# Seven slots of 120 rows, x first in the queue, shared folds, and three products of zeros on TensorE

**Trace summary.** One profiled execution on the slowest core, in us unless ns is written; L12 is line 12 of the kernel. 1 busy time (PEld: TensorE's weight loads), 2 busy tenths in 40 slices (PEclk: granted clock), 3 DMA queues, 4 the chain that ended last, 5 costly groups with the idle time before them and its releaser, 6 DMA issues.

```text
span 866.2 us, 11289 instructions
## 1 busy us (share of the span) xinstructions
PE 854.1 (99%) x3912; PEld 704.5 (81%) x3912; DVE 435.1 (50%) x660; ACT 435.4 (50%) x474; POOL 558.1 (64%) x321
## 2 busy tenths in 40 slices
PE   6999999999999999999999999999999999999998
PEld 6578878778888888878888887877888888888886
DVE  5375445455555455445545554545545545455552
ACT  2474554554554554555545446455455445545543
POOL 1169978845566996956555897875555555566563
PEclk9999999999999999999999999999999999999999
DMA  9651120030015103012005212003000101000101
GB/s 272 209 143 55 37 89 6 1 121 25 1 51 131 37 19 93 1 50 73 25 0 140 61 37 81 14 0 121 26 1 26 60 0 45 2 1 11 39 1 49
DMA packets 27410, 46.66 MB, mean 54 GB/s; under 512 B 4900, under 2 KB 15880, under 8 KB 27364
## 3 DMA queue, kind: packets, MB, share of 16 engines
q1 hardware_dynamic: 27365, 46.01, 17.7%
HBM read 27.34 MB, written 18.66 MB: 53 GB/s over the span
## 4 chain that ended last, share of the span: by engine, by line
PE 96%; DVE 2%; issue 1%; DMA 0%; ACT 0%; DVEq 0%; ACTq 0%
PE acc L485 20%; PE acc L491 20%; PE acc L487 20%; PE ring L454 10%; PE ring L455 10%; PE ring L456 10%; PE ring L416 2%; PE ring L449 2%; PE acc L505 1%; PE ring L431 1%; PE ring L432 1%; DMA xin<-x_dev 0%; PE ring L531 0%; DVE wo_lo L693 0%; DVE base L708 0%
## 5 line engine op out<-in xcount | busy, mean ns | idle before, releaser
L360 POOL TENSOR_TENSOR g_lo<-g,g_hi 128x1024 fp32r<-128x1024 f32 (+1 forms) x192 | 454.4, 2367 | 271.9 <-ACT g_hi L610 271.8
L608 ACT ACTIVATE g<-h 128x1024 f32<-128x1024 f32 (+1 forms) x192 | 200.5, 1044 | 384.9 <-DVE h L713 384.7
L708 DVE SCALAR_TENSOR_TENSOR base<-u_mid,e_mid,ring 128x512 f32<-128x512 f32 (+1 forms) x192 | 141.3, 736 | 321.2 <-PE ring L456 321.2
L491 PE MATMUL acc<-g_lo,wo_hi 128*128 128x512 f32 (+1 forms) x768 | 297.2, 387 | 0.0
L485 PE MATMUL acc<-g_hi,wo_hi 128*128 128x512 f32 (+1 forms) x768 | 297.1, 387 | 0.0
L487 PE MATMUL acc<-g_hi,wo_lo 128*128 128x512 f32 (+1 forms) x768 | 297.0, 387 | 0.0
L610 ACT ACTIVATE g_hi<-h 128x1024 fp32r<-128x1024 f32 (+1 forms) x192 | 197.1, 1027 | 0.0
L491 PEld LDWEIGHTS acc<-g_lo,wo_hi 128*128 128x128 f32 x768 | 144.5, 188 | 28.2
L485 PEld LDWEIGHTS acc<-g_hi,wo_hi 128*128 128x128 f32 x768 | 144.7, 188 | 27.8
L487 PEld LDWEIGHTS acc<-g_hi,wo_lo 128*128 128x128 f32 x768 | 144.3, 188 | 27.8
L712 DVE TENSOR_TENSOR h<-base,ring 128x512 f32<-128x512 f32 (+1 forms) x192 | 130.0, 677 | 19.4
(11 more groups left out here) (50 smaller groups left out, 471.8 us busy)
## 6 DMA issues: line engine op xcount, KB each, us to landing
xin<-x_dev SPq DMA_DIRECT2D x28, 384.0 KB, 5.0
out_t<-out_sb SPq DMA_DIRECT2D x32, 256.0 KB, 2.2
a_in<-a_scr SPq DMA_DIRECT2D x48, 128.0 KB, 2.3
a_scr<-a_out SPq DMA_DIRECT2D x12, 384.0 KB, 3.0
out_t<-out_sb SPq DMA_DIRECT2D x16, 241.0 KB, 3.6
win<-w_in SPq DMA_DIRECT2D x4, 512.0 KB, 5.9
wout<-w_out SPq DMA_DIRECT2D x2, 1024.0 KB, 6.9
u_mid<-mid_rows SPq DMA_DIRECT2D x8, 256.0 KB, 3.9
```

The source lines that it names most:

```text
L360: nc.gpsimd.tensor_tensor(g_lo[r % LAG][:, :, 0:WIDTH[j]], g[:, r % 2, :, 0:WIDTH[j]], g_hi[r % LAG][:, :, 0:WIDTH[j]].bitcast(f32), ALU.s ...
L491: last = nc.tensor.matmul(acc[:, a, 0:WIDTH[j]], wo_hi[:, f, w], g_lo[r % LAG][:, s, 0:WIDTH[j]], start=False, stop=f == FB - 1)
L608: nc.scalar.activation(g[:, r % 2, :, 0:WIDTH[j]], h[:, r % 2, :, 0:WIDTH[j]], ACT.Silu)
L708: nc.vector.scalar_tensor_tensor(base[:, r % 2, w], u_mid[j][:, :], e_mid[:, f:f + 1], ring[:, half, 0, w], ALU.mult, ALU.add).then_inc(ba ...
```

**Timings so far.**

- time, median of 3 (lowest to highest): 867.45 us (867.05 to 868.24)
- the profiled execution's own time: 867.98 us
- span of the profile: 866.2 us
- PE, PEld busy: 854.1, 704.5 us (99%, 81% of the span)
- DVE, ACT, POOL busy: 435.1, 435.4, 558.1 us
- share of PE in the chain that ended last: 96%

**Computes.**

```python
X = np.fft.fft(x, axis=1)                       # x: 4 x 3008 x 256, f32
x = np.fft.fft(X, axis=2).real.astype(np.float32).reshape(12032, 256)
h = x @ w_in                                    # 256 x 2048
g = h * (1.0 / (1.0 + np.exp(-h)))
return (g @ w_out).astype(np.float32)           # 2048 x 256
```

**Patch.**

- Slots: seven of 120 rows (5 x 24) in place of four of 120 and four of 96 rows; the extra rows of the mid point and their zeros go, the table has 8 x 120 columns per row in place of 6 x 96, and the second part of the first transform covers three slots.
- First batch: slots are folded and multiplied in groups of 2, 2, 2 and 1; two groups are folded on TensorE by accumulation, two by VectorE. The second x load comes ahead of the table.
- Queue: x, then the middle column's inputs, `fold`, all of `w_in`, and only then the stores of the first transform; half of `w_out` ahead of the read of `a_in`.
- Middle column: one product with `dft64` and one with an identity replace 24 narrow products; its row of the odd weights is no longer cleared by GpSimd but has a table in which it fits.
- Weights: six of the eight banks are transformed ahead of the first unit, as before, in an order shared by TensorE, ScalarE and VectorE; the splits of `w_out` come one unit later.
- Three products of 512 columns on zeros are put ahead of the first transform.

The core of the diff; unchanged in it are the loop over the units and the layers' products.

```diff
-GROUPS, SLOTS = 4, 8
-ROWS1 = K1 * GROUPS
-ROWS0 = ROWS1 + K1
+GROUPS, SLOTS = 5, 7
+ROWS = K1 * GROUPS
+N2_ROWS = GROUPS * SLOTS
 XBUF = 4
+PARTS = [(0, 4), (4, SLOTS)]
+FIRST_GROUPS = [(0, 2), (2, 4), (4, 6), (6, 7)]
+FOLDED_BY_PE = 2
+WEIGHTS = [(odd, q) for odd in (1, 0) for q in range(4)]
+EARLY_WEIGHTS = 6
+WARM_UP = 3
...
-DFT47_AFTER = [18, 19, 30, 31]
+DFT47_AFTER = [18, 19, 28, 29]
...
             def load_x(b, c):
-                if not isinstance(b, int) or b or c >= XBUF:
+                if c >= XBUF:
                     sp.wait_ge(xs_ready, b * SLOTS + c - XBUF + 1)
-                n = ROWS0 if c == 0 else ROWS1
-                sp.dma_start(xin[0:n, c % XBUF], x[b, c, 0:n]).then_inc(x_loaded[c % XBUF], 16)
...
-            def store_um(slot, w):
-                half, _, read, _ = ring_slot(slot)
+            def store_um():
+                half, _, read, _ = ring_slot(UM_SLOT)
                 sp.wait_ge(freed[half], read)
-                sp.dma_start(mid_rows[:, w], um[:, w]).then_inc(um_stored, 16)
+                sp.dma_start(mid_rows.rearrange("b m n -> (b m) n"), um[:, :]).then_inc(um_stored, 16)
+            def store_w_mid():
+                sp.wait_ge(mid_row_ready, 4)
+                sp.dma_start(w_mid.rearrange("(a n) -> a n", a=1),
+                             mid_row[:, :, :].rearrange("a q n -> a (q n)")).then_inc(mid_row_stored, 16)
+            def load_e_mid():
+                sp.wait_ge(mid_row_stored, 16)
+                sp.dma_start(e_mid[:, :], w_mid.rearrange("(f p) -> p f", p=P),
+                             allow_slow_non_contiguous=True).then_inc(e_mid_loaded, 16)
...
             load_x(0, 0)
+            load_x(0, 1)
             sp.dma_start(dft47[:, :, :], dft47_t).then_inc(dft47_loaded, 16)
-            for c in range(1, SLOTS):
+            for c in range(2, SLOTS):
                 load_x(0, c)
-            sp.dma_start(fold[:, :, :, :], fold_t).then_inc(fold_loaded, 16)
             sp.dma_start(xm[:, :, :, :], x_mid).then_inc(xm_loaded, 16)
             sp.dma_start(mid47[:, :, :, :], mid47_t).then_inc(mid47_loaded, 16)
-            load_win(0)
-            store_a_first(0)
+            sp.dma_start(fold[:, :, :, :], fold_t).then_inc(fold_loaded, 16)
+            for q in range(4):
+                load_win(q)
             sp.dma_start(dft64[:, :, :], dft64_t).then_inc(dft64_loaded, 16)
-            load_win(1)
-            store_a_first(2)
-            load_win(2)
-            store_a_first(4)
-            load_win(3)
-            store_a_first(6)
+            sp.dma_start(ident[:, :], ident_t).then_inc(ident_loaded, 16)
+            for i in range(len(FIRST_GROUPS)):
+                store_a_first(i)
+            load_wout(0)
             load_a(0, 0)
-            sp.wait_ge(mid_row_ready, 4)
-            sp.dma_start(w_mid.rearrange("(a n) -> a n", a=1),
-                         mid_row[:, :, :].rearrange("a q n -> a (q n)")).then_inc(mid_row_stored, 16)
-            sp.wait_ge(mid_row_stored, 16)
-            sp.dma_start(e_mid[:, :], w_mid.rearrange("(f p) -> p f", p=P),
-                         allow_slow_non_contiguous=True).then_inc(e_mid_loaded, 16)
-            store_um(UM_FIRST_SLOT, slice(0, WIDTH[0]))
-            load_wout(0)
+            load_wout(1)
+            store_um()
+            store_w_mid()
             sp.wait_ge(um_stored, 16)
             load_mid(0, 0)
-            load_wout(1)
-            store_um(UM_SLOT, slice(WIDTH[0], COLS))
-            sp.wait_ge(um_stored, 32)
+            load_e_mid()
             load_mid(0, 1)
             load_mid(0, 2)
...
-        def even_odd_x(eng, ops, b, c):
-            n = rows(c)
-            eng.wait_ge(xs_ready, b * SLOTS + c + 1)
-            ops.tensor_tensor(xeo[0:n, c % 2, 0], xs[0:n, c % 2, 0:2], xs[0:n, c % 2, 2:4], ALU.add)
-            ops.tensor_tensor(xeo[0:n, c % 2, 1], xs[0:n, c % 2, 0:2], xs[0:n, c % 2, 2:4],
-                              ALU.subtract).then_inc(xeo_ready, 1)
+        def even_odd_x(eng, ops, b, c, n=1):
+            eng.wait_ge(xs_ready, b * SLOTS + c + n)
+            at, to = slice(c % 2, c % 2 + n), slice(c % 4, c % 4 + n)
+            ops.tensor_tensor(xeo[:, to, 0], xs[:, at, 0:2], xs[:, at, 2:4], ALU.add)
+            ops.tensor_tensor(xeo[:, to, 1], xs[:, at, 0:2], xs[:, at, 2:4], ALU.subtract).then_inc(xeo_ready, n)
+        def corner_x(eng, ops, b, c, n=1):
+            eng.wait_ge(xeo_ready, b * SLOTS + c + n)
+            lo, hi = (xeo[:, c % 4:c % 4 + n, :, i, :].rearrange("p i s d -> p s i d") for i in range(2))
+            ops.tensor_tensor(xc[:, 0:2, c:c + n], lo, hi, ALU.add)
+            ops.tensor_tensor(xc[:, 2:4, c:c + n], lo, hi, ALU.subtract).then_inc(xc_ready, n)
 ...
-            nc.gpsimd.memset(xin[ROWS1:ROWS0, 1:XBUF], 0.0).then_inc(x_zeroed, 1)
+            nc.gpsimd.memset(base[:, 0, :], 0.0).then_inc(zeroed, 1)
             pool.wait_ge(xm_loaded, 16)
             nc.gpsimd.tensor_tensor(xm_eo[:, 0], xm[:, 0], xm[:, 1], ALU.add)
             nc.gpsimd.tensor_tensor(xm_eo[:, 1], xm[:, 0], xm[:, 1], ALU.subtract).then_inc(xm_folded, 1)
-            pool.wait_ge(eo_lo_ready, 4)
-            nc.gpsimd.memset(o_hi[0:1, :].bitcast(f32), 0.0).then_inc(o_row_zero, 1)
-            nc.gpsimd.memset(o_lo[0:1, :].bitcast(f32), 0.0).then_inc(o_row_zero, 1)
...
+            def dft47_table(kind, s, part):
+                return dft47[:, kind * 2 + s + 2 * (kind and part)]
             def dft47_part(b, q, half, used):
                 part, kind = q // 2, q % 2
-                n = rows(part * SLOTS // 2)
+                first, end = PARTS[part]
                 pe.wait_ge(freed[half], used)
-                pe.wait_ge(xc_ready, (b - 1) * SLOTS + part * (SLOTS // 2) + SLOTS // 2)
+                pe.wait_ge(xc_ready, b * SLOTS + end)
                 for s in range(2):
-                    at = kind * 2 + s
-                    last = nc.tensor.matmul(ring[0:ROWS1, half, s, :], dft47[0:n, at],
-                                            xc[part][0:n, at].rearrange("p i d -> p (i d)"),
+                    last = nc.tensor.matmul(ring[0:ROWS, half, s, 0:(end - first) * P], dft47_table(kind, s, part),
+                                            xc[:, kind * 2 + s, first:end].rearrange("p i d -> p (i d)"),
                                             start=True, stop=True)
...
-            def dft47_first(c, half, used):
-                n = rows(c)
-                pe.wait_ge(xeo_ready, c + 1)
-                if used is not None:
+            def dft47_first(i):
+                half, used, _, _ = ring_slot(GROUP_SLOT[i])
+                first, end = FIRST_GROUPS[i]
+                n = (end - first) * P
+                if GROUP_SLOT[i] >= 2:
                     pe.wait_ge(freed[half], used)
+                pe.wait_ge(xeo_ready if i < FOLDED_BY_PE else xc_ready, end)
                 for kind in range(2):
                     for s in range(2):
-                        at = kind * 2 + s
-                        dst = ring[0:ROWS1, half, 0, at * P:at * P + P]
-                        nc.tensor.matmul(dst, dft47[0:n, at], xeo[0:n, c % 2, s, 0], start=True, stop=False)
-                        last = nc.tensor.matmul(dst, dft47[0:n, at + 2 * kind], xeo[0:n, c % 2, s, 1],
-                                                start=False, stop=True)
+                        dst = ring[0:ROWS, half, kind, s * n:s * n + n]
+                        table = dft47_table(kind, s, int(first >= PARTS[1][0]))
+                        if i < FOLDED_BY_PE:
+                            nc.tensor.matmul(dst, table, xeo[:, first:end, s, 0], start=True, stop=False)
+                            last = nc.tensor.matmul(dst, dft47[:, 6 + s] if kind else table, xeo[:, first:end, s, 1],
+                                                    start=False, stop=True)
+                        else:
+                            last = nc.tensor.matmul(dst, table,
+                                                    xc[:, kind * 2 + s, first:end].rearrange("p i d -> p (i d)"),
+                                                    start=True, stop=True)
                 last.then_inc(filled, 1)
...
-            def transform_weights(parity, banks):
-                for q in banks:
-                    pe.wait_ge(win_loaded[q], 16)
-                    if parity == 0:
-                        pe.wait_ge(eo_lo_ready, q + 1)
-                    for k in range(2):
-                        last = nc.tensor.matmul(acc[:, q, :], fold[:, k, parity, :],
-                                                win[:, k, q * 512:q * 512 + 512], start=k == 0, stop=k == 1)
-                    last.then_inc(eo_done, 1)
+            def transform_weights(t):
+                odd, q = WEIGHTS[t]
+                pe.wait_ge(win_loaded[q], 16)
+                if t >= 4:
+                    pe.wait_ge(eo_lo_ready, t - 4 + 1)
+                for k in range(2):
```

(228 more changed lines are left out.)

86 lines of the change are left out of this document (43 added, 43 removed).

**Predicted.** TensorE was taken to bound most of the span, transfers and VectorE the changed first stage. An earlier layer 1 (4 us) plus the loop (2.6 us) gave 6.6 us, for 860.8 us, range 857.5 to 863.8 us.

**After the run.** Change in run time: +0.58%.

The changed kernel takes 873.59 us (870.66 to 874.65) against 867.51 us (867.05 to 868.24) in the same comparison: a ratio of 1.0058, 95% interval 1.0039 to 1.0077. It is 6.1 us slower. Its profiled execution is one of 873.59 us, with a span of 871.7 us.

The account below looks back on a forecast made before the run.

Parts of the forecast that it names:

- The fill that follows does the same VectorE work and only shifts: First units after layer 1 begins: VectorE's work stays the same, so the fill only moves in time, with no change counted.
- Layer 1 starts about 4 us before 39.87 us: Start of the kernel: first stage, shorter middle column and its moved first transform together bring layer 1 about 4 us earlier.
- The last folds and products: End of the first stage: they end at about 22 us, against 23.28 us before, about 1.3 us gained.
- x was to move at 280 GB/s: Start: x and its table, about 3.9 MB, take 14 us at this rate; the last x comes near 17 us.
- The shorter middle column: After the first stage: 24 narrow products, 0.92 and 1.91 us, become two short ones; its 0.8 us first transform moves earlier.
- One way to slower: Fill: middle weights queue behind output weights, land 9 us late; about 869.8 us. Slower by over 0.2% had chance 0.04.
- The loop's 2.6 us: Repeated part: 12 products lose 128 of 512 columns each, 0.215 us apiece, saving 2.6 us; called the firmest gain.
- three products of zeros ahead of the first transform: Start of the kernel: this warm-up delays nothing and brings little, the first stage being bound by transfers and VectorE.

**Why the prediction was wrong.**

The forecast was 860.8 us, 6.6 us faster; the kernel became 6.1 us slower, 12.8 us above the forecast. Two steps failed: the fill (the first units, before layer 2 follows in its rhythm) was put at no change and cost 6.1 us in the trace, and layer 1 was to begin 4 us earlier and began 2.7 us later. The step that made the kernel slower is "The fill that follows does the same VectorE work and only shifts".

**The main cause is the order of the splits of `w_out` in that fill.** The work is the same, but the change puts three of the four splits on VectorE between units 2 and 3, where there were two, and has ScalarE round their inputs later, behind unit 2's activations. VectorE waited 1.59 us for ScalarE. One split then took 2.45 us, where the shortest took 1.21 us, while GpSimd was subtracting. VectorE's sum of unit 3, from which the next products follow, came 15.79 us after that of unit 0 instead of 12.44 us. TensorE, with nothing to do for 3.2 us, then ran at 1.2 GHz for about 5.9 us, 0.40 us a product instead of 0.22 us, which cost 2.7 us more. With the splits put back alone the kernel took 868.07 instead of 873.59 us: 5.5 of the 6.1 us. The two stretches, from the sum of unit 0 to that of unit 3 and from there to the second tile's odd transform, went back from 15.79 and 10.88 to 12.04 and 8.16 us, where the kernel before had 12.44 and 8.16 us.

The Trainium skill, "SBUF — State Buffer", section "Who interferes with whom", says that a VectorE instruction with both inputs in SBUF contends with a GpSimd instruction that reads SBUF; the 2.45 us agree, though no run here takes GpSimd away.

**"Layer 1 starts about 4 us before 39.87 us" failed too.** It started 2.7 us after. Three things make that up:
- The last folds and products were to end at about 22 us; the weights began at 27.1 us. x was to move at 280 GB/s, the mean of the kernel before over its first 23.28 us. Where x moves almost alone, the kernel before did reach 272 GB/s (6.5 to 11.7 us), but the changed kernel had 238 (9 to 15 us), and the sixth slot's sum waited for x until 17.48 us. The rate differs between executions: in that with two extra products the same loads moved at 280 GB/s.
- Behind it stood VectorE's chain of sums and folds, which kept the third group of slots from TensorE until 21.31 us. TensorE's clock fell in that wait of 2 us, so the third group took 2.73 us against 1.96 us where it did not fall, and the first two banks of weights 4.43 us against 3.5 us for the next two. With two extra products put into the wait the clock stayed and layer 1 began 4.6 us earlier, though about 2 us of that is the luck of x, which came earlier in that execution. With x loaded in whole rows the clock stayed in the same wait without them, so that the two products are what keeps it is likely, not shown.
- The shorter middle column was counted at 2.7 us. From the first weights to layer 1 the kernel took 15.5 us (27.09 to 42.55) instead of 16.7 us, 1.2 us back; with the two extra products, where the weights ran at full clock, it was 14.5 us, 2.1 us back.

The Trainium skill, "TensorE: Matmul & The Clock Gate", section "What's actually happening", says that the throttled clock is the default and that activity releases it. The trace agrees: 0.50 of full clock behind the 3.2 us without products, and 0.22 us a product again from 70.2 us on.

**An earlier start alone would not have paid.** One way to slower had been named: the middle weights, which the first sums need, landing 9 us later than needed, and the fill starting 5 us late. They did land 9 us later than before, at 44.0 instead of 35.0 us (asked for at 40.1 and 32.2 us, 3.9 and 2.8 us to landing), but not later than needed: layer 1 was late as well, and the first sum came at 44.22 us, behind its products. So this is not what made the changed kernel slower. Where layer 1 began earlier they did hold it up. With the two extra products VectorE waited 4.9 us for them, the first sum came at 42.70 us, and with the late splits behind it the kernel took 872.11 us. With x in whole rows layer 1 began 2.7 us earlier, VectorE waited 4.7 us, and the kernel took 872.43 us. The small store of the middle row, for which the queue waits before it asks for these weights, stood behind 1 MB of `w_out`. With the splits back, moving that 1 MB behind it ended the wait, and the time was 866.41 instead of 868.07 us, though the traces of these two kernels show only 0.3 us of that at the sum of unit 3. With the two extra products as well it was 865.20 us, 0.33% under the kernel before (0.21 to 0.46%), which is 4.4 us above the forecast still.

**The loop's 2.6 us were right.** Twelve products of 384 instead of 512 columns were to give them. From the second tile's odd transform to the last transform the kernel took 682.9 instead of 685.7 us, and 683.2 us with the splits back. That the three products of zeros ahead of the first transform would delay nothing and bring little was not contradicted: without them the time was 874.88 us, not told apart from 873.59 us.

What stays open: how much of the late first stage is the clock and how much the arrival of x, which differed by 2 us between executions of the same loads; why x moved slower than in the kernel before in most of them; and the 0.5 us by which the stretch behind the last transform became shorter.

**What to carry to other kernels.**

A fill that keeps its work is not a fill that only shifts: where two engines hand work to each other, write down who waits for whom ahead of the next unit, since one more instruction in front of that unit costs its wait, and then the clock that the idle TensorE loses. When a change moves a start earlier, look for what lands next (here a chain of three small transfers behind a large load) before counting the gain. A transfer rate read from one execution is not firm: the same loads of x moved at 230 to 280 GB/s, which belongs into the range.

**What the runs showed of the hardware.**

- A wait of about the same length does not always bring the clock down: ahead of the third group, after 1.9 to 2.3 us without products, four profiles show it fall (0.57 to 0.67 granted in the 4 us from 21 us on) and one, with x in whole rows, keep it at 1.00. That this makes the spread of the changed kernel's times, 870.66 to 874.65 us, where the kernel before spreads over 1.2 us, is not shown.
- What three products of zeros at the start did for the clock differed: the first group behind them ran at full pace throughout in two profiles (after waits of 2.1 and 2.3 us), for its first 0.9 to 1.4 us in two others (1.8 and 2.2 us), and at half pace for 6.1 us in two more (3.1 and 3.2 us).
- The granted clock in a window can miss a slow start. In the kernel before, the first products took 0.43 us where the same products later took 0.22 us, in a window with a granted clock of 1.00. Without the products of zeros, too, the first group ran at half pace until 14.3 us with 1.00 granted from 9 to 15 us. The pace of equal products shows it.
- A slot of 480 KB came every 2.2 us in pieces of 2 KB and every 2.0 to 2.1 us in pieces of 4 KB, with all 16 DMA engines busy; in another execution pieces of 2 KB came every 1.6 to 2.1 us. In these profiles the pieces matter less than the execution.
- Where a VectorE split and a GpSimd subtraction overlap, the one that starts later is the longer one: in the changed kernel the split that began 0.9 us into the subtraction took 2.45 instead of 1.21 us. With the splits put back, a split of 1.21 us kept its length and the subtraction that began 0.4 us into it took 2.94 instead of 2.28 us.
